# Gate and value of two units in a row, then two projections, in the second feed-forward of an attention and two-MLP kernel

### Which function is being tuned?

```python
# attention with a decaying state gives x, 3072 tokens of 384 features
def _moe_ref(x, w_in, w_out):              # first feed-forward, 384 -> 2048 -> 384
    h = x @ w_in
    sp = np.where(h > 20.0, h, np.log1p(np.exp(np.minimum(h, 20.0))))
    g = h * np.tanh(sp)
    return (g @ w_out).astype(np.float32)

def _moe2_ref(x, w_gate, w_val, w_out):    # second feed-forward, 384 -> 1536 -> 384
    gate = 1.0 / (1.0 + np.exp(-(x @ w_gate)))
    val = x @ w_val
    return (gate * val @ w_out).astype(np.float32)
```

### Which lines change?

In the second feed-forward TensorE does nothing at even steps; at the odd step i it does gate and value of units i - 1 and i, and then the projections of units i - 2 and i - 1. The number of matmuls and their operands stay as they were. The first unit's gate and value are still done ahead of this stage, so the step (0, 1) leaves them out. The copies of the accumulators to the row buffers on ScalarE come one step later in its program order. TensorE's peeled steps at the head go from 3 to 4, and the tail of both loops is one step longer.

```diff
@@ scalar
             def glu(p, i):
-                if (at := back(p, i, 2, N2, NPASS)) and at[1] >= N2 - TP:
+                if (at := back(p, i, 3, N2, NPASS)) and at[1] >= N2 - TP:
                     sums_out(*at)
...
-            run(act, NPASS, N2, PEELED, 2, glu)
+            run(act, NPASS, N2, PEELED, 3, glu)
@@ tensor
             def mlp2(p, i):
-                if isinstance(p, int) and (p, i) == (0, 0):
+                if i % 2 == 0:
                     return
-                for lag, do in ((0, gate_val), (1, project2)):
+                for lag, do in ((1, gate_val), (0, gate_val), (2, project2), (1, project2)):
+                    if do is gate_val and lag == 1 and isinstance(p, int) and (p, i) == (0, 1):
+                        continue
                     if at := back(p, i, lag, N2, NPASS):
                         do(*at)
 
             run(pe, NPASS, POS1, LOOK + TP, LOOK, mlp1, 2)
-            run(pe, NPASS, N2, 1 + TP, 1, mlp2)
+            run(pe, NPASS, N2, 2 * TP, 2, mlp2)
```

### What does the profiler show before the change?

How to read it: one execution, slowest core, us unless ns; L and a number is a source line. 1 busy time by engine, 2 the same in 40 slices (tenths; PEclk the granted TensorE clock), 3 DMA queues, 4 the chain that set the end, 5 groups by cost and what they waited for, 6 DMA issues and landing times.

```text
span 1008.4 us, 14276 instructions
## 1 busy us (share of the span) xinstructions
PE 986.8 (98%) x4885; PEld 817.0 (81%) x4885; DVE 537.5 (53%) x766; ACT 527.6 (52%) x895; POOL 132.1 (13%) x150
## 2 busy tenths in 40 slices
PE   5999999999999999999999999999999999999997
PEld 4989898888878888878888888888888888888886
DVE  7999996767767777678777322222222222222221
ACT  4676677878888878888877222212211122211112
POOL 2232336000000000035555400000000000000000
PEclk9999999999999999999999999999999999999999
DMA  6666641000000000011111100000100000000001
GB/s 205 200 213 197 206 131 49 15 1 1 1 1 0 0 0 0 0 31 47 48 47 48 39 1 1 1 1 21 43 0 0 0 0 31 32 0 1 1 1 63
DMA packets 36492, 42.27 MB, mean 42 GB/s; under 512 B 2912, under 2 KB 24928, under 8 KB 36448
## 3 DMA queue, kind: packets, MB, share of 16 engines
q1 hardware_dynamic: 36448, 41.69, 13.4%
HBM read 36.96 MB, written 4.72 MB: 41 GB/s over the span
## 4 chain that ended last, share of the span: by engine, by line
PE 87%; DVE 6%; issue 4%; ACT 2%; DMA 1%; DVEq 0%; ACTq 0%
PE banks L904 28%; PE banks L906 28%; PE banks L905 27%; DVE suffix L698 2%; DVE prefix L715 2%; PE banks L930 2%; PE banks L945 1%; DVE probs L732 1%; PE banks L950 1%; ACT qt L508 0%; DVE state L746 0%; PE banks L935 0%; DMA out_dram<-rows_out 0%; PE banks L960 0%; PE banks L970 0%
## 5 line engine op out<-in xcount | busy, mean ns | idle before, releaser
L904 PE MATMUL banks<-xhi,whi 128*128 (+1 forms) x720 | 284.6, 395 | 0.0
L906 PE MATMUL banks<-xhi,wlo 128*128 (+1 forms) x720 | 283.1, 393 | 0.0
L905 PE MATMUL banks<-xlo,whi 128*128 (+1 forms) x720 | 280.5, 390 | 0.0
L863 DVE TENSOR_TENSOR prod<-prod,banks 128x512 f32<-128x512 f32 x72 | 49.5, 688 | 288.8 <-PE banks L906 288.8
L904 PE MATMUL banks<-ghi,whi 128*128 128x512 f32 x504 | 199.4, 396 | 1.6 <-DVE xraw L847 1.3
L906 PE MATMUL banks<-ghi,wlo 128*128 128x512 f32 x504 | 197.7, 392 | 0.0
L905 PE MATMUL banks<-glo,whi 128*128 128x512 f32 x504 | 196.3, 389 | 0.0
L906 PEld LDWEIGHTS banks<-xhi,wlo 128*128 128x128 f32 x720 | 135.1, 188 | 32.3
L905 PEld LDWEIGHTS banks<-xlo,whi 128*128 128x128 f32 x720 | 135.2, 188 | 30.9
L904 PEld LDWEIGHTS banks<-xhi,whi 128*128 128x128 f32 x720 | 135.1, 188 | 28.6
L596 ACT ACTIVATE prod<-banks 128x512 f32<-128x512 f32 x72 | 43.1, 598 | 185.6 <-PE banks L906 184.8
(11 more groups left out here) (74 smaller groups left out, 961.8 us busy)
## 6 DMA issues: line engine op xcount, KB each, us to landing
xb<-f_dram SPq DMA_DIRECT2D x24, 256.0 KB, 3.1
kb<-k_dram SPq DMA_DIRECT2D x24, 256.0 KB, 3.3
qb<-q_dram SPq DMA_DIRECT2D x24, 256.0 KB, 3.6
raw<-w_out_dram SPq DMA_DIRECT2D x28, 192.0 KB, 2.3
vb<-v_dram SPq DMA_DIRECT2D x24, 192.0 KB, 2.4
out_dram<-rows_out SPq DMA_DIRECT2D x15, 256.0 KB, 2.2
raw<-w_in_dram SPq DMA_DIRECT2D x16, 192.0 KB, 2.5
raw<-w_gate_dram SPq DMA_DIRECT2D x12, 192.0 KB, 2.5
```

Of the source, the lines that this page charges most:

```text
L863: dve.tensor_tensor(prod[:, i % NPROD], prod[:, i % NPROD], h_ps[1][:, :], ALU.mult).then_inc(p_done, 1)
L904: pe.matmul(ps, hi, xh, start=first, stop=False)
L905: pe.matmul(ps, hi, xl, start=False, stop=False)
L906: return pe.matmul(ps, lo, xh, start=False, stop=last)
```

### How fast was the old version?

| what | value |
|---|---|
| time before, median of 3 runs | 1010.26 us (1009.83 to 1011.07) |
| profiled execution, its own time | 1010.55 us |
| its span in the trace | 1008.4 us |
| TensorE matmul busy | 986.8 us, 98% of the span |
| VectorE busy | 537.5 us, 53% |
| ScalarE busy | 527.6 us, 52% |
| GpSimd busy | 132.1 us, 13% |
| granted TensorE clock, mean | 0.998 |

### Faster or slower?

The edit hardly moved the run time (-0.23%).

| | before | after |
|---|---|---|
| median of 20 runs each | 1010.01 us | 1008.10 us |
| ratio, 95% interval | | 0.9977 (0.9971 to 0.9984) |
| profiled execution, its own time | 1010.55 us | 1008.62 us |
| its span | 1008.4 us | 1006.5 us |
| second feed-forward, from the start of its first matmul behind the first feed-forward's last projection to the start of the last | 443.13 us | 440.50 us |

What follows compares the result with a forecast made beforehand. The prediction took TensorE to bound the second feed-forward; with no new wait, and the old wait's minus 0.2 us not reaching the end, the terms summed to 0.0 us. It forecast 1010.2 us, range 1009.2 to 1011.6 us.

Steps and rivals of the forecast that it cites:

- the term for the matmuls themselves: Second feed-forward, TensorE: matmuls 0.230 us apart are only moved, none taken away, so their time changes by 0.0 us.
- The rival that was named: All 1944 matmuls of the second feed-forward at 0.233 us, 0.003 us more each: about 1016 us; slower by over 0.2%, chance 0.07.
- No new wait: Second feed-forward, TensorE: the second gate's nine matmuls, 2.07 us, cover the first unit's product; no wait is added.
- The high part of the second unit: It waits for the pair's first projection, up to 2.1 us, then about 1.4 us for two parts; its projection comes some 10 us later.
- The row copies: About 1.6 us for three, between sigmoids with over 2 us of room, done before the next pass's first projection.
- The old wait ahead of the last projection goes: End of the second feed-forward: two projections lie behind the last value, minus 0.2 us on TensorE, not reaching the end.
- The end hangs on the second to last projection: Kernel's end: a copy waits 3.92 us for a store, in a chain starting at that projection's end, whose time doesn't move.

### Why was the prediction wrong?

The prediction said no change, 1010.2 us with a range of 1009.2 to 1011.6 us; measured were 1008.1 us and a ratio of 0.9977 (0.9971 to 0.9984), so faster by a little over the bound of 0.2%.

**The main cause of the outcome.** TensorE's matmuls are not equally far apart. Behind a switch between streaming x and streaming the product they stand further apart, for some ten matmuls where x follows the product. The change halves these switches, from two in each unit to one. Two units took 12.415 us before and 12.347 us after. That is 2.2 us in 33 pairs. With the last projection's wait the stage became 2.63 us shorter, and 2.16 us of this reached the end of the kernel. With four switches in a unit instead of two, the distances alone made the stage 1.9 us longer. The switch costs because of where the two buffers lie in SBUF. With the projection streaming x instead of the product, and nothing else changed, the stage fell from 443.13 to 438.27 us and all matmuls but those near the last four of its 36 blocks of weights, which lie high in SBUF, stood 226.7 ns apart. With the product placed low in SBUF beside x and the weights, the kernel in its old order of work took 999.20 us. There the change's new order saved little but the wait: 438.22 against 437.82 us for the stage. With the projection writing another PSUM bank nothing moved (443.09 us).

**The step that failed: the term for the matmuls themselves, put at nothing in "The sum is 0.0 us".** The prediction said that the change takes no matmul away and only moves them, and so that the end of the second to last projection "doesn't move". It moved by 2.16 us. The step took the distance between matmuls, 0.230 us, as a constant of the instruction. What it held constant was the mean of three groups that differ, 231.8 ns in gate, 227.1 ns in value, 230.8 ns in the projection. Gate and value do nine matmuls each, of one shape and with the same streamed operand, so the 4.7 ns between them hinted at what stood before them, which is just what the change alters. That it was this, and not the PSUM bank or the wait, took the runs to show. At 1944 matmuls a nanosecond is 1.9 us, near the whole bound of 0.2%. The trace of the kernel before held the three means at this resolution.

**The rival that was named had the right quantity and the wrong sign.** The prediction gave the distance between matmuls as the strongest way to the other side, and only as slower, with 0.233 us as the pace that all might take. Those 18 matmuls at 0.233 us were gate and value with weights that lie high in SBUF, while x lies low. They are the strongest case of the same effect. No order of work that was run made the others like them: with the ordinary weights gate and value stood at 231.8 ns at most, even with four switches in a unit.

**No new wait: right.** The high part of the second unit did wait for the first projection of its pair. In one pair the product was ready at 884.84 us and the high part began at 886.28 us, 1.4 us later, and VectorE stood idle for 2.1 us ahead of the low part. TensorE waited for nothing in the whole stage. The row copies ended in time as well. They were not moved alone in any run, so their own share is shown only by the absence of a wait.

**The old wait ahead of the last projection goes: right.** It was 0.20 us of idle time, and 0.36 us from start to start.

**The end hangs on the second to last projection: right in mechanism.** The last copy on VectorE still waited for a store, 3.63 us instead of 3.92 us. The old wait's 0.36 us lie behind the start of that chain and did not shorten it. The chain's start, though, did move, since all the matmuls ahead of it stand closer. From the stage's first matmul to the start of the second to last projection's last matmul it was 440.61 us before and 438.45 us after. In the two profiled executions the store in the chain also took 2.44 us instead of 3.37 us. The order of the matmuls doesn't explain this: with the product low in SBUF it took 2.28 us in both orders.

The Trainium skill, page "TensorE: Matmul & The Clock Gate", section "Back-to-back issue gap", puts the isolated gap of warm matmuls with N = 512 columns at N / 2.4 + 2.5, or about 216 ns, and the sustained spacing of matmuls that each come with a weight load at about 131 ns. This case agrees with neither: its smallest sustained distance is 226.7 ns, for fp32r matmuls that each come with a weight load. By either figure the order of the work would not matter at all.

### What carries over to other kernels?

When TensorE never waits, its time is the number of matmuls times their distance, so read that distance group by group and by what stood before the group. Groups of the same shape that differ by 2% can point to a cost that depends on order or on place. Before reordering the work to dodge such a cost, try to move the buffers: here a new order won 0.23%, and placing the product's two buffers low won 1.1%, half of it in the first feed-forward, after which the new order was worth nothing more. If the matmuls of a kernel with large buffers are slower than those of the same shape elsewhere, compare the SBUF addresses of the streamed and the stationary operand.

### What did the runs show of the hardware?

The pattern over all runs is one of two parts of SBUF, low and high. In the second feed-forward most weights lie low in every layout that was run. The last four of its 36 blocks (a projection, then a gate, a value and a projection) are the last weights and have buffers of their own. In bytes of a partition, the other weights lie at 16,512 to 114,816, x ends at 188,544 in the kernel before and at 196,736 in the kernel with product and x both low, and matmuls with both operands in these places settled at 226.7 ns. The last weights (205,504 to 217,792) and the product (217,792 to 225,984) are high in the kernel before. With one operand low and the other high the matmuls were slower, about 229 ns for the product with low weights and 233.3 ns for x with the last weights. With both high they were fast again, 226.7 ns. The other layouts fit: with product and x low, both met the last weights, then at 213,696 to 225,984, at 233 to 234 ns, and with x's low part moved to 186,784 to 223,648 gate and value stood at some 233.5 ns, while the product, then at 139,392 to 147,584, settled at 226.7 ns. The kernel after shows two of these cases at its end. The first two lines are 18 matmuls apart, gate and value with the last weights (x low, weights high). The other two are nine apart, the product with them (both high):

```profile
986.86 0.39 PE L904 MATMUL banks<-xhi,whi 128*128 128x512 f32 x1
...
991.06 0.39 PE L904 MATMUL banks<-xhi,whi 128*128 128x512 f32 x1
...
997.32 0.39 PE L904 MATMUL banks<-ghi,whi 128*128 128x512 f32 x1
...
999.36 0.39 PE L904 MATMUL banks<-ghi,whi 128*128 128x512 f32 x1
```

4.20 us for 18 is 233 ns each, 2.04 us for nine is 227 ns. Where between 194,688, where x's last tile begins in its highest fast place, and 205,504 the border lies, if it is a sharp one, was not located. Nor was it tried why the slow phase lasts about ten matmuls after both operands are on the same side again: behind a projection the distances ran 234, 231, 233, 236, 224, 231, 236, 228, 233, 231 and then 227, 226, 227 ns, the same each time to one or two nanoseconds. A mechanism behind this is not shown by any run.

The effect reached the first feed-forward too, which was 5.8 us shorter with product and x both low. The busy time of one stretch of it, first of the kernel before and then of the kernel with product and x both low in the old order, has 218 and 222 matmuls in 50 us, at a busy share of 100% and the full granted clock in both:

```profile
300.00:350.00 50.00, 50.00 (x218) 40.79 (x218) 35.77 (x54) 41.55 (x68) 0.00 (x0) 1.00 0.00 0
```

```profile
300.00:350.00 50.00, 50.00 (x222) 41.39 (x222) 36.47 (x55) 42.45 (x68) 0.00 (x0) 1.00 0.00 0
```

The other engines didn't slow TensorE: matmuls beside busy ScalarE and VectorE stood at 226.7 ns like those beside none. The Trainium skill, page "SBUF — State Buffer", section "Who interferes with whom", says the same, that TensorE never waits on another engine at SBUF, and the trace agrees. It also says that TensorE reads its streamed operand and its weights through two independent ports. The ports aside, the place of the one against the place of the other made 3% here.
